# Exponential's bias and scale from one VectorE step of three operands in place of two steps

**Trace summary.** How to read it: one execution, slowest core, us unless ns; L and a number is a source line. 1 busy time by engine, 2 the same in 40 slices (tenths; PEclk the granted TensorE clock), 3 DMA queues, 4 the chain that set the end, 5 groups by cost and what they waited for, 6 DMA issues and landing times.

```text
span 439.7 us, 8335 instructions
## 1 busy us (share of the span) xinstructions
PE 430.8 (98%) x3023; PEld 321.3 (73%) x3023; DVE 275.8 (63%) x607; ACT 237.4 (54%) x474; POOL 132.1 (30%) x102
## 2 busy tenths in 40 slices
PE   7999999999999999999999999999999999999996
PEld 6777786776866768767676645468888888888885
DVE  3868676677766777667753511079984865557561
ACT  5877777778777787777863311158541322122211
POOL 2757755577555765557000000000000000000000
PEclk9999999999999999999999999999999999999999
DMA  5554565445644455457619499990000200020002
GB/s 173 182 210 138 190 191 138 155 143 184 192 139 153 136 189 193 119 173 229 213 33 345 167 366 400 409 377 16 1 1 0 97 0 2 0 95 2 0 1 95
DMA packets 27529, 64.31 MB, mean 146 GB/s; under 512 B 2928, under 2 KB 7024, under 8 KB 26992
## 3 DMA queue, kind: packets, MB, share of 16 engines
q1 hardware_dynamic: 27216, 63.38, 42.3%
q10 hardware_dynamic: 288, 0.59, 0.4%
HBM read 57.87 MB, written 3.15 MB: 139 GB/s over the span
## 4 chain that ended last, share of the span: by engine, by line
PE 93%; DVE 3%; ACT 2%; DMA 1%; issue 1%; SPq 0%; ACTq 0%; DVEq 0%
PE ps L591 17%; PE ps L613 15%; PE ps L603 13%; PE ps L873 10%; PE ps L875 10%; PE ps L874 10%; PE ps L771 3%; PE ps L792 3%; PE ps L852 2%; PE ps L581 2%; DMA arena<-in_qk 1%; DVE low_raw L1031 1%; ACT arena L894 1%; PE ps L573 1%; PE ps L622 1%; PE ps L656 1%
## 5 line engine op out<-in xcount | busy, mean ns | idle before, releaser
L1031 DVE TENSOR_REDUCE low_raw<-ps 128x1 f32<-128x768 f32 x96 | 91.5, 953 | 58.8 <-PE ps L591 58.4
L894 ACT ACTIVATE arena<-ps,exp_bias,exp_scale 128x768 f32<-128x768 f32 x96 | 95.3, 992 | 13.2 <-DVE exp_scale L1034 9.8
L591 PE MATMUL ps<-stack_b,stack_a 96*128 96x384 f32 (+1 forms) x384 | 92.4, 362 | 1.7 <-ACT arena L894 1.2
L888 ACT COPY arena<-ps 128x384 f32<-128x384 f32 x144 | 63.7, 477 | 34.2 <-PE ps L603 34.2
L591 PEld LDWEIGHTS ps<-stack_b,stack_a 96*128 96x128 f32 (+1 forms) x384 | 62.4, 189 | 25.9 <-ACT arena L894 23.7
L603 PE MATMUL ps<-const,arena 128*128 128x128 f32 x576 | 78.9, 272 | 0.4 <-ACT arena L888 0.3
L873 PE MATMUL ps<-w_high,g_high 128*128 128x512 f32 x192 | 74.8, 389 | 0.7 <-DVE g_low L1196 0.7
L875 PE MATMUL ps<-w_high,g_low 128*128 128x512 f32 x192 | 74.7, 389 | 0.0
L874 PE MATMUL ps<-w_low,g_high 128*128 128x512 f32 x192 | 74.7, 389 | 0.0
L603 PEld LDWEIGHTS ps<-const,arena 128*128 128x128 f32 x576 | 68.7, 140 | 4.5 <-ACT arena L894 0.5
L613 PE MATMUL ps<-arena 128*64 128x384 f32 x384 | 68.8, 494 | 0.0
(11 more groups left out here) (116 smaller groups left out, 408.7 us busy)
## 6 DMA issues: line engine op xcount, KB each, us to landing
ring_lo<-in_moe_w SPq DMA_DIRECT2D x6, 2048.0 KB, 12.2
ring_lo<-in_moe_w SPq DMA_DIRECT2D x12, 1024.0 KB, 5.7
arena<-in_qk SPq DMA_DIRECT2D x31, 384.0 KB, 3.5
arena<-in_moe_w SPq DMA_DIRECT2D x3, 2048.0 KB, 8.8
out<-ring_lo SPq DMA_DIRECT2D x12, 256.0 KB, 2.1
arena<-in_v SPq DMA_DIRECT2D x15, 192.0 KB, 2.4
x_sb<-in_moe_w SPq DMA_DIRECT2D x2, 1024.0 KB, 6.5
ring_lo<-in_moe_w_in SPq DMA_DIRECT2D x1, 2048.0 KB, 21.8
```

Of the source, the lines that this page charges most:

```text
L591: last = nc.tensor.matmul(s_ps[p % 2][:, c, :], a[r][0:used, rows], b[r][0:used, cols], start=(a is stack_a1), stop=(a is stack_a2))
L888: nc.scalar.copy(probs_t[:, place(r, p), b * HALF:(b + 1) * HALF, :], ring[b].rearrange("p (a s) -> p a s", a=HALF)).then_inc(t_taken[b], 1)
L894: nc.scalar.activation(probs[:, p % 2, :].rearrange("p (c s) -> p c s", c=2), s_ps[p % 2], ACT.Exp, bias=exp_bias[:, r, p:p + 1], scale=ex ...
L1031: nc.vector.tensor_reduce(low, s_ps[p % 2], axis=AX.XY, op=ALU.min).then_inc(min_found, 1)
```

**Old kernel.**

| | us |
|---|---|
| time, median of 3 runs | 441.5 (441.06 to 441.55) |
| span of the profiled execution | 439.7 |
| PE (TensorE matmul) busy | 430.8 (98%) |
| DVE (VectorE) busy | 275.8 (63%) |
| ACT (ScalarE) busy | 237.4 (54%) |
| POOL (GpSimd) busy | 132.1 (30%), all in attention |
| DVE minimum, L1031, 96 times | 91.5, mean 953 ns |
| ACT exponential, L894, 96 times | 95.3, mean 992 ns |

**Task.**

```python
mask = q_bucket[:, :, :, None] == k_bucket[:, :, None, :]
scores = scale * np.matmul(q, k.transpose(0, 1, 3, 2))
scores = np.where(mask, scores, -1000000000.0)
scores = scores - np.max(scores, axis=-1, keepdims=True)
attn = np.exp(scores)
attn = attn / (np.sum(attn, axis=-1, keepdims=True) + 1e-09)
return np.matmul(attn, v).astype(np.float32)
```

**Change tried.** The minimum is written into the first of two neighbouring columns (`low_pair`), whose second column is set to -1 once, at the start. One `scalar_tensor_tensor` then compares the minimum (read twice, by a step of zero) with 1e9 and multiplies the result with the pair: column 0 becomes the bias and column 1 the scale. It takes the place of two `tensor_scalar` steps. VectorE also has a memset and one wait more, at the start.

```diff
--- before.py
+++ after.py
@@ -91,9 +91,8 @@
         ones = sb("ones", [P, P])
         small_at = -(-nc.sbuf_base // 32) * 32
         small = sb("small", [P, HC])
-        low_raw = sb("low_raw", [P, 2, TILES])
-        exp_scale = sb("exp_scale", [P, 2, TILES])
-        exp_bias = sb("exp_bias", [P, 2, TILES])
+        low_pair = sb("low_pair", [P, 2, TILES, 2])
+        exp_pair = sb("exp_pair", [P, 2, TILES, 2])
         row_sum = sb("row_sum", [P, 2, TILES])
         denom = sb("denom", [P, TILES])
         recip = sb("recip", [P, TILES])
@@ -191,6 +190,7 @@
 
         ones_set = sem("ones_set")
         consts_in = sem("consts_in")
+        pairs_set = sem("pairs_set")
         phi_in = sem("phi_in")
         qk_in = [sem(f"qk_in{r}") for r in range(2)]
         q_high = sem("q_high")
@@ -892,7 +892,7 @@
                 g = m * TILES + p
                 act.wait_ge(min_ready, g + 1)
                 nc.scalar.activation(probs[:, p % 2, :].rearrange("p (c s) -> p c s", c=2), s_ps[p % 2], ACT.Exp,
-                                     bias=exp_bias[:, r, p:p + 1], scale=exp_scale[:, r, p:p + 1],
+                                     bias=exp_pair[:, r, p, 0:1], scale=exp_pair[:, r, p, 1:2],
                                      accum_out=row_sum[:, r, p:p + 1]).then_inc(probs_ready, 1)
 
             def take_o(m):
@@ -1027,12 +1027,11 @@
             def mins(m, r, p):
                 g = m * TILES + p
                 dve.wait_ge(scores_ready, g + 1)
-                low = low_raw[:, r, p:p + 1]
+                low = low_pair[:, r, p, 0:1]
                 nc.vector.tensor_reduce(low, s_ps[p % 2], axis=AX.XY, op=ALU.min).then_inc(min_found, 1)
                 dve.wait_ge(min_found, g + 1)
-                nc.vector.tensor_scalar(exp_bias[:, r, p:p + 1], low, EMPTY, low, ALU.is_lt, ALU.mult)
-                nc.vector.tensor_scalar(exp_scale[:, r, p:p + 1], low, EMPTY, -1.0, ALU.is_lt, ALU.mult)\
-                    .then_inc(min_ready, 1)
+                nc.vector.scalar_tensor_tensor(exp_pair[:, r, p, :], low.broadcast_to([P, 2]), EMPTY, low_pair[:, r, p, :],
+                                               ALU.is_lt, ALU.mult).then_inc(min_ready, 1)
 
             def take_hashes():
 
@@ -1056,6 +1055,7 @@
                     .then_inc(x_scaled, 1)
 
 
+            nc.vector.memset(low_pair[:, :, :, :].rearrange("p r t w -> p (r t w)"), -1.0).then_inc(pairs_set, 1)
             dve.wait_ge(consts_in, DMA)
             dve.wait_ge(qk_in[0], 2 * DMA)
             nc.vector.tensor_scalar(stack_b1[0][:, :], both[:, 1, :], k_scale, None, ALU.mult).then_inc(k_high, 1)
@@ -1073,6 +1073,7 @@
             dve.wait_ge(qk_in[1], 2 * DMA)
             nc.vector.tensor_scalar(stack_b2[1][0:D, :], both_second[0:D, 1, :], k_scale[0:D, :], None, ALU.mult)\
                 .then_inc(k_again, 1)
+            dve.wait_ge(pairs_set, 1)
             mins(0, 0, 0)
             mins(0, 0, 1)
             dve.wait_ge(hash_ready, 2)
```

**Effect.** Change in run time: +5.7%.

| | before | after |
|---|---|---|
| time, median (range) | 441.49 us (441.06 to 441.55) | 465.46 us (465.2 to 468.06) |
| span of the profiled execution | 439.7 | 465.9 |
| DVE small steps: number, time | 192, 0.21 and 0.14 us each | 96, 0.540 us on average, 51.8 us in all |
| ACT exponential, idle before it | 13.2 us | 40.9 us |
| POOL busy | 132.1 us | 132.4 us |

The ratio is 1.0566, with a 95% interval of 1.0544 to 1.0587. The profiled execution of after took 467.7 us, 2.2 us over the median, so differences of the two spans come out some 2 us large.

What follows compares the result with a forecast made beforehand. TensorE was taken as the bound, its transposes, scores and products with v following without a gap. Exposed waits of 9 us over 15 heads, less 0.5 us saved, gave 450 us, range 440.8 to 462, with chance 0.70 for slower by over 0.2%.

Steps and rivals of the forecast that it cites:

- The cause: On VectorE: the new step reads both tensor operands from SBUF and may have to wait for the GpSimd step under way.
- The saving: Where the pipeline is empty, one step of about 0.2 us replaces two: 0.07 to 0.1 us each, 0.5 us in six places.
- the wait of one head: Four of six steps a head wait 0.7 to 0.9 us, two partly exposed: 0.6 us a head, 9 us over 15 heads.
- the phase of before: In the old trace, the step at 132.12 would wait for the GpSimd step ending at 132.38, some 0.25 us late.
- Nothing absorbed it: Behind the step at 132.12, the exponential's sum is read until 133.51 and the scores need it at 133.56, 0.05 us later.

**Why the prediction was wrong in size and right in cause.**

The kernel became slower by 24.0 us (441.49 to 465.46), where 450 us was forecast, in a range of 440.8 to 462. The cause is that the new step reads two tensors from SBUF and so waits until the GpSimd step under way is done, and that in nearly every head it asks just as GpSimd's 1.8 us step begins. Shown: with the minimum read as a scalar per partition and the compared constant as a tensor in PSUM the kernel took 440.59 us, with the same step and that constant in SBUF 465.47 us, and with GpSimd's steps cut to an eighth of their columns and VectorE's work as in the changed kernel 441.21 us.

- **The cause was right.** The prediction said that the new step might have to wait for GpSimd. In the trace of after 14 of the 96 new steps take over 1.5 us, 2 more over 0.7 and 28 more over 0.3, where an undisturbed one takes 0.16 us; together that is 36.4 us of waiting (51.8 less 96 times 0.16). The Trainium skill ("SBUF — State Buffer", section "Who interferes with whom") says that VectorE with two SBUF inputs contends with a GpSimd instruction that reads SBUF, and that this contention is an exclusive lock; the trace agrees, with the new step's end at 133.90 and that of the GpSimd step at 133.88. Whether a GpSimd step that only writes would block it was not tried.
- **The saving was right in size.** It was put at 0.5 us, for some 0.1 us in six places where the pipeline is empty. With the waits taken away by the constant in PSUM, the one step gave 0.7 us (441.3 to 440.59, ratio 0.9986, 0.9976 to 0.9995). That it came in those six places is not shown.
- **The step that failed is the wait of one head.** It was put at 0.6 us: four of six steps would meet a wait of half a GpSimd step, 0.7 to 0.9 us, two of them would be partly exposed, and 15 heads would make 9 us. In the trace of after three tiles of a head wait, tiles 5 and 2 some 0.2 to 0.5 us each, and tile 0 a whole GpSimd step, 1.67 us. Measured, a head takes 15.6 us in place of 13.8 (the spacing of GpSimd's step L550, 13 intervals: 202.8 us in place of 179.6), so 1.8 us a head, three times the estimate. That is 23.2 us of the 26.2 us between the two profiled spans. One more such wait lies behind the last interval, and the first L550 starts 1.0 us later than before. This profiled execution, 2.2 us over the median, had 14 steps over 1.5 us; the same step with its constant in SBUF, profiled at 465.6 us, had 13. Whether that wait is the 2.2 us is not shown.
- **Why it is three times.** The prediction took the phase of before: tile 0 would ask 0.26 us before the GpSimd step under way ends, and lose about as much. (It set the step's start, 132.12, against that end, 132.38; with tile 0 alone on the new step, the step that asked 0.25 us early took 0.27 us, 0.11 more than undisturbed.) Its sum also took the waits as if drawn at random. They are tied to each other. Tile 5's wait, 0.46 us (0.62 less 0.16), ends together with a GpSimd step. From that moment VectorE needs 0.54 us of scaling and 0.94 us of minimum, and GpSimd 1.47 us for its next step, so both come to their next one in the same hundredths of a microsecond, and GpSimd's 1.8 us step goes first: in 13 of 14 heads the new step starts within 0.01 us of it, and in the first, 0.2 us behind it. Shown by parts: with the one step in tile 0 alone the kernel took 442.5 us, with it in every tile but 0 445.2 us, and with it in tiles 5 and 0 alone 465.22 us.
- **Nothing absorbed it, as said.** Before, tile 0's exponential was done 0.05 us before TensorE's next scores could use it. Counted from the start of GpSimd's L550, tile 0's minimum ends at 2.61 us before and 2.81 us after, and its exponential starts at 2.95 us before and 4.72 us after: 1.77 us later, the head's whole loss. TensorE's wait for VectorE's copy behind that step, 1.10 us a head, is 15.0 us in 14 heads. The waits of the other tiles are mostly absorbed: with tile 0 on the two old steps the others waited 22.4 us in all, and the kernel lost 3.9 us (445.2 us).
- **The range** ended at 462 us and should have held the case in which one whole GpSimd step is lost in each head: 14 times 1.8 us is 25 us, some 466 us from the same rows.

**What to carry to other kernels.**

Before two steps are joined into one, count the tensors that the new one reads from SBUF: with a second one it may wait for whatever GpSimd is doing, and with one of them in PSUM, or read as a scalar per partition, it did not wait here. Where a wait ends together with a step of the other engine, the phase of the two is fixed from there on, so lay the following steps of both side by side and don't count on half a step on average. For the bound of the range, price one whole step of the other engine in every round (a round is a head here).

**What the runs showed of the hardware.**

- A wait of VectorE for GpSimd stands in the trace as busy time of the waiting step: the same form takes 160 to 1843 ns, and all 96 together have 3.3 us of idle time before them. Minimum and maximum of a form show it; its mean (540 ns) hides it, and so does the busy share (63% before, 65% after).
- A step of only two elements a partition waits until the GpSimd step ends, up to 1.84 us. GpSimd lost nothing to it (L507 1830 ns before, 1815 ns after).
- With the recorded starts of both within 0.01 us of each other (132.07 both in the changed kernel; 129.88 and 129.89 with the new step in tiles 5 and 0 alone), GpSimd went first each time, in 13 heads of each, although in some the trace has VectorE's start earlier. GpSimd's step before has 0.04 or 0.05 us left there by its record, so the records don't tell which asked first. Where the new step starts 0.08 or 0.09 us before a GpSimd step (tile 1 of 14 heads, as 135.79 and 135.88), it takes 0.16 us and does not wait.
- A scalar per partition read from SBUF doesn't count as one of the two inputs: with it and one tensor from SBUF all 96 steps took 219 to 222 ns beside GpSimd (the other tensor, the constant, lay in PSUM). The old step for the bias, too, read the minimum from SBUF as tensor and as scalar: all 96 took 213 to 216 ns, though 44 of them started with over 0.5 us of a GpSimd step left. Such a scalar costs 0.06 us against the form with the constant in the instruction (220 and 160 ns).
